# Attention scores in 64x64 quarters of the TensorE array, and another schedule for one set of weight loads

### What is the reference?

```python
gamma = 1.0 - 2.0 ** (-5.0 - np.arange(H))
state = np.zeros((B, H, D, D))
for t in range(S):
    state = gamma[None, :, None, None] * state + np.einsum('bhd,bhe->bhde', k[:, :, t], v[:, :, t])
    y[:, :, t] = scale * np.einsum('bhd,bhde->bhe', q[:, :, t], state)
x = y.transpose(0, 2, 1, 3).reshape(B * S, H * D)                  # 1536 x 512
x = gate_w * (np.maximum(x @ w1[expert], 0) @ w2[expert])         # up to 384 tokens for each of 8 experts
h = x @ w_in                                                       # 1536 x 2048
out = ((a[0] + a[1]*h + a[2]*h**2 + a[3]*h**3) / (1 + |b[0]|*|h| + |b[1]|*h**2 + 1e-6)) @ w_out
```

### What does the change do?

1. The 128x128 block of scores of one head, made by one matmul before (64 rows and 128 columns of the array), is made by two: keys 0 to 63 with all 128 queries, in array columns 0 to 63, and keys 64 to 127 with queries 64 to 127 alone, in array columns 64 to 127. The block of keys 64 to 127 with queries 0 to 63, which the mask sets to zero, is no longer computed; VectorE still reads it, so these parts of the two PSUM banks are set to zero once at the start. The order of the matmuls becomes: head pair, key half, head of the pair.
2. The second weights (w2) of the first expert are loaded one piece behind each of the tiles 6 to 9, instead of two pieces behind each of the tiles 8 and 9.

```diff
@@ dve_const
             e.memset(cum[:, :], 0.0).then_inc(s_zm, 1)
+            for r in range(2):
+                e.memset(bank[2 + r][D:P, :], 0.0).then_inc(s_zm, 1)
@@ pe_scores
             wait(e, s_mk, 2 * t)
-            for h in range(H):
-                r, p = h % 2, h // 2
-                rows = slice(r * D, (r + 1) * D)
-                last = e.matmul(bank[2 + r][:, p * P:(p + 1) * P], kT[t % 2][rows, p, :], qT[t % 2][rows, p, :],
-                                start=True, stop=True)
+            if t == 0:
+                e.wait_ge(s_zm, 5)
+            for p in range(HP):
+                for c in range(2):
+                    for r in range(2):
+                        rows, keys = slice(r * D, (r + 1) * D), slice(c * D, (c + 1) * D)
+                        last = e.matmul(bank[2 + r][keys, p * P + c * D:(p + 1) * P], kT[t % 2][rows, p, keys],
+                                        qT[t % 2][rows, p, c * D:P], start=True, stop=True)
             last.then_inc(s_sc, 1)
@@ sync engine, the loop over the tiles
                 if 2 <= t < 2 + PIECES:
                     sp_first_weights(0, 0, t - 2, PIECES)
-                elif NT - 4 <= t < NT - 4 + PIECES // 2:
-                    for part in range(2):
-                        sp_first_weights(0, 1, (t - (NT - 4)) * 2 + part, PIECES)
+                elif 2 + PIECES <= t < 2 + 2 * PIECES:
+                    sp_first_weights(0, 1, t - 2 - PIECES, PIECES)
@@ vector engine
-            e.wait_ge(s_zm, 3)
+            e.wait_ge(s_zm, 5)
```

### What does the profiler show before the change?

One profiled execution on the slowest core, in us unless ns is written; L12 is line 12 of the kernel. 1 busy time (PEld: TensorE's weight loads), 2 busy tenths in 40 slices (PEclk: granted clock), 3 DMA queues, 4 the chain that ended last, 5 costly groups with the idle time before them and its releaser, 6 DMA issues.

```text
span 523.1 us, 8748 instructions
## 1 busy us (share of the span) xinstructions
PE 515.6 (99%) x3204; PEld 430.8 (82%) x3204; DVE 416.6 (80%) x757; ACT 325.5 (62%) x508; POOL 81.3 (16%) x97
## 2 busy tenths in 40 slices
PE   7999999999999999999999999999999999999997
PEld 6888888888798887988788888888888888888885
DVE  3578788595684956859899999988888887887876
ACT  3555648475574755759768866666666657656552
POOL 3535354440110101003100000004000001100000
PEclk9999999999999999999999999999999999999999
DMA  9999969969958558712330000003000000100002
GB/s 212 250 252 250 296 205 400 395 192 398 391 225 323 194 211 291 307 37 81 95 146 1 21 20 2 0 1 121 1 20 21 1 1 21 60 1 0 1 1 80
DMA packets 65072, 72.27 MB, mean 138 GB/s; under 512 B 41218, under 2 KB 41730, under 8 KB 65028
## 3 DMA queue, kind: packets, MB, share of 16 engines
q1 hardware_dynamic: 58836, 58.42, 33.9%
q0 software_dynamic: 3136, 9.46, 5.3%
q10 hardware_dynamic: 3056, 3.82, 2.1%
HBM read 59.09 MB, written 12.60 MB: 137 GB/s over the span
## 4 chain that ended last, share of the span: by engine, by line
PE 95%; DMA 2%; DVE 1%; SPq 1%; POOL 1%; issue 1%; POOLq 0%
PE up_low L967 8%; PE up_low L969 8%; PE up_low L968 8%; PE bank L967 6%; PE bank L969 6%; PE bank L968 6%; PE up_high L973 5%; PE up_low L973 5%; PE yrows L967 4%; PE up_high L969 4%; PE yrows L968 4%; PE yrows L969 4%; PE up_high L968 4%; PE up_high L967 4%; PE bank L283 2%; PE up_low L974 2%
## 5 line engine op out<-in xcount | busy, mean ns | idle before, releaser
L892 DVE TENSOR_TENSOR T<-raw,T 128x1024 fp32r<-128x1024 f32 x60 | 71.5, 1220 | 38.0 <-ACT T L886 38.0
L886 ACT ACTIVATE T<-raw 128x1024 fp32r<-128x1024 f32 x60 | 60.5, 1069 | 33.8 <-PE bank L969 33.4
L967 PE MATMUL up_low<-x2H,T 128*128 128x512 f32 x176 | 69.4, 394 | 0.0
L968 PE MATMUL up_low<-x2L,T 128*128 128x512 f32 x176 | 68.6, 390 | 0.0
L969 PE MATMUL up_low<-x2H,T 128*128 128x512 f32 x176 | 68.5, 389 | 0.0
L1551 ACT ACTIVATE sq<-up_low 128x512 f32<-128x512 f32 x44 | 26.2, 596 | 64.7 <-PE up_low L969 64.4
L1572 DVE SCALAR_TENSOR_TENSOR wa<-sq,coef,wa 128x512 f32<-128x512 f32 x48 | 36.0, 749 | 28.8 <-ACT wa L1553 28.8
L967 PE MATMUL bank<-T,hL 128*96 128x512 f32 (+1 forms) x128 | 50.9, 398 | 0.0
L969 PE MATMUL bank<-T,hH 128*96 128x512 f32 (+1 forms) x128 | 50.2, 392 | 0.0
L968 PE MATMUL bank<-T,hH 128*96 128x512 f32 (+1 forms) x128 | 50.0, 390 | 0.0
L1565 ACT ACTIVATE rc<-wa,cst 128x512 f32<-128x512 f32 x48 | 34.8, 726 | 20.4 <-DVE wa L1572 15.6
(11 more groups left out here) (211 smaller groups left out, 1212.0 us busy)
## 6 DMA issues: line engine op xcount, KB each, us to landing
raw<-in_moe_w_dram SPq DMA_DIRECT2D x14, 2048.0 KB, 11.2
raw<-in_moe_w_dram SPq DMA_DIRECT2D x8, 512.0 KB, 4.8
w_out_raw<-in_moe_w_out_dram SPq DMA_DIRECT2D x4, 1024.0 KB, 15.9
qin<-in_q_dram SPq DMA_DIRECT2D x12, 256.0 KB, 4.6
kin<-in_k_dram SPq DMA_DIRECT2D x12, 256.0 KB, 5.0
vin<-in_v_dram SPq DMA_DIRECT2D x12, 256.0 KB, 5.0
xbuf<-xt SPq DMA_DIRECT2D x12, 256.0 KB, 3.9
ybuf<-ysb ACTq DMA_DIRECT2D x8, 256.0 KB, 4.7
```

The costliest lines, as they stand in the source:

```text
L886: e.activation(W[w][:, 0, cols], raws[par][:, w, cols], ACT.Copy).then_inc(r.wH[w], 1)
L892: e.tensor_tensor(W[w][:, 1, cols], raws[par][:, w, cols], W[w][:, 0, cols].bitcast(F32), ALU.subtract).then_inc(r.wL[w], 1)
L967: nc.tensor.matmul(out_, aL, bH, start=start, stop=False)
L968: nc.tensor.matmul(out_, aH, bL, start=False, stop=False)
```

### How long did it take before?

| | |
|---|---|
| time, median of 3 (range) | 525.7 us (524.5 to 525.85) |
| profiled execution: its time / its span | 524.91 / 523.1 us |
| TensorE (matmul) busy | 515.6 us, 99% |
| VectorE / ScalarE / GpSimd busy | 416.6 / 325.5 / 81.3 us |
| chain that ended last, share of TensorE | 95% |
| granted TensorE clock | 1.0 over the span |

### What did the forecast say?

TensorE's unbroken chain through the attention was taken as the bound: twelve score groups at 1.05 instead of 1.09 us give -0.5 us, the w2 move 0 us, from 525.7 to 525.2 us, range 523.6 to 527.2.

### Did it help?

Run time stayed within half a per cent, up by 0.44%.

The changed kernel takes 527.86 us (median of 20, 525.63 to 528.49) against 525.11 us for the kernel before (20 runs, 524.02 to 525.97): ratio 1.0044, 95% interval 1.0034 to 1.0054, or +2.75 us. The profiled execution took 528.0 us with a span of 526.2 us, 3.1 us more than before.

A forecast was written before the change was run, and what follows sets the result against it.

The forecast's parts named there:

- The sizes of the score group: Attention on TensorE: a tile's scores, 1.09 us before, were taken as 1.05 us, -0.5 us over twelve tiles.
- the stream of the longest quarter: Score group: if keys 0 to 63 streaming all 128 queries bound it, 1.02 us, -0.8 us in all.
- the instructions: Score group: if instructions and weight loads bound it, twice the state product, 1.20 us, +1.3 us in all.
- the saved quarter does not shorten the group: Score group: keys 0 to 63 keep as long a stream as before; the saved quarter was not on the longest side.
- what the values take: Attention: the values' matmuls, 16 instructions in two streams, take 1.02 us; a stream-bound score group would take the same.
- what the scores take is on the path, twelve times: Attention: TensorE hardly waits, its groups form the chain, so the scores' time change counts twelve times; -0.5 us taken.
- loaded about two tiles of 5.5 us ahead: Attention loads: a k tile lands in 4.9 us, issued about two tiles ahead, so earlier w2 pieces should cost 0 us.
- The w2 pieces two tiles earlier cost nothing: Attention DMA: moving 1 MB of w2, landing 5.2 us after issue and needed only behind the attention, costs 0 us.
- The two memsets at the start cost nothing: Kernel start: the two extra memsets fall before the first q and k arrive.
- The strongest way to the other side: Attention: scores at twice the state product plus longer k waits, about +2.3 us, 528.0 us; slower by over 0.3%: 0.22.
- two state products: Score group: the state product's 16 instructions in four quarters take 0.60 us, so 32 would take 2 x 0.60 = 1.20 us.

The follow-up runs named there:

- full quarters: Quartered scores with w2 pieces as in the kernel before, but keys 64 to 127 computed again with all 128 queries: 529.93 us, ratio 1.0085 to the kernel before.

### Why was the prediction wrong?

The forecast was 525.2 us (523.6 to 527.2), which is 0.5 us less than the 525.7 us that stood for the kernel before, and most likely no change; the kernel became 2.75 us slower (527.86 against 525.11 us, ratio 1.0044, 1.0034 to 1.0054).

**The main cause** is the second set of quarter matmuls, 384 TensorE instructions, beside loads that keep the DMA engines almost full through the attention. With the first key half alone, at the same pace and in the same shape, the kernel took 524.11 us; with both halves 527.91 us (both with the w2 pieces where they were before). With q, k and v loaded as 2 KB rows, so that the DMA engines stood at 0.65 to 0.86 of their time instead of 0.93 to 1.06, the quarters with both halves were 1.0 us faster than the scores of before (524.43 against 525.42 us). The loss is made of waits of TensorE: in the changed kernel 0.83 us for rows that stood behind a late w1 piece, 0.36 us for VectorE, 1.77 us for k, 0.16 us for code in the attention, and 0.53 us for code at 259 us, against about 0.23 us gained in each tile.

- **The sizes of the score group.** The forecast bounded it between 1.02 us (the stream of the longest quarter) and 1.20 us (the instructions) and took 1.05 us, against 1.09 us before. The chain shows 0.86 us, outside these bounds. The gain on TensorE was 0.23 us a tile, not 0.04 us. That the saved quarter does not shorten the group was right: with all 128 queries for the second half too, the tiles that wait for nothing took 5.30 us, as with the short quarters. That it would then take what the values take, 1.02 us, was wrong: the shape alone, 64 array columns instead of 128 for the same eight matmuls, brought 0.86 us.
- **The step that failed: what the scores take is on the path, twelve times, and a k tile, "loaded about two tiles of 5.5 us ahead", has time to spare.** Both were read from a kernel in which TensorE hardly waits. In that same kernel the ninth and tenth k tile were issued 6.6 and 7.0 us ahead of their use, not 11 us, and landed after 5.4 and 6.1 us: 1.2 and 0.9 us to spare, beside DMA engines busy for 0.93 to 1.06 of the stretches. In the changed kernel these k tiles took 6.7 and 6.1 us and TensorE waited for them, and for the next, 1.77 us in all. The forecast put such waits at nothing, and counted the 32 instructions by their time on TensorE alone. That they also come by DMA, three packets of 16 KB more in the page, was not in the sum.
- **The w2 pieces two tiles earlier cost nothing: right.** Alone they gave 525.60 us, ratio 1.0001 (0.9992 to 1.0010).
- **The two memsets at the start cost nothing: nothing in the runs speaks against it.** The kernel with the first key half alone has them and was faster than the kernel before.
- **The strongest way to the other side** (the group as long as two state products, 1.20 us, and longer waits for k behind the earlier w2 pieces) had nearly the right time, 528.0 us, by luck: the first cause was false, and of the second k was waited for, but with the w2 pieces where they were before as well (0.44 and 0.61 us).
- **Not seen at all: the stall behind a jump.** The program before the last stage became 384 instructions longer. In the kernel before, 128 instructions that are never executed produced the same stall (0.86 us), and 128 more took it away from the changed kernel. It is worth 0.4 to 0.9 us by the traces; the total of the changed kernel moved only from ratio 1.0044 to 1.0037 with it gone, which is within the interval.

What is shown: the loss needs both the second key half and the loads of before. Shown as well is that single stalls are waits for code: TensorE stood for 0.16, 0.97 and 2.61 us behind the same 1068th matmul instruction in three kernels and went on 1.4 us after a code packet had been moved. What is only argued is that the code is behind the waits for k and for the rows too, 2.6 us of those in the changed kernel; the second key half also reads operands, and the cheap loads also hold SyncE's queue for a shorter time, and no run takes these apart. The kernel before with 384 instructions of met waits added to its code could not tell, because with them it took 39.0 us more. Open are also the 2 us by which full quarters were slower than short ones at the same instruction count (529.93 against 527.91 us, with intervals that overlap), which would speak for a part of the matmuls' own; how much each of the waits weighs by itself; and why the rows' store one tile later cost the kernel before 2.6 us. With the loads of before, no version with both key halves beat the kernel before; the best, with later stores and pieces, gave 525.10 us (ratio 1.0012, 0.9989 to 1.0035).

### What carries over to other kernels?

Where the busiest engine never waits, look how much time its loads have to spare (issue to landing against issue to use) before counting a gain on it: here k had 0.9 to 1.2 us, 0.23 us a tile were gained on TensorE, and more than all of it was lost in waits. Count the instructions of a change as well as their time: splitting a matmul into two adds code that has to be fetched (28 packets instead of 25), and it moves all later code. Whether a stall depends on where the code lies can be tried with instructions in a branch that is never entered, and where the code packets stand in the trace says whether it was waited for.

### What had not been expected of the hardware

- 32 instructions in 64x64 quarters ran in 0.86 us, 27 ns each, less than the 16 of 64x128 (1.09 us). The next groups' rows stayed as they were (0.60 us and 1.02 us).
- TensorE can stand still for 0.41 to 0.86 us between equal matmuls in the last stage, behind a jump, with the DMA engines at 0.35 to 0.66 of their time meanwhile, depending on 128 instructions that never run. It goes on 1.2 to 1.6 us after a packet of code has been moved.
- Waits that are already met are not free on TensorE: 32 instructions of them made a group of scores 2.1 to 2.5 us longer at the full clock, 0.065 to 0.079 us each. The kernel with 384 took 39.0 us more, and the granted clock fell to 0.88 over the first 110 us.
